# A gated-delta attention core on one Trainium2 core: the state half of y moved ahead, two banks filled in turn by matmul, the keys' preparation moved into the second chunk, two preparation banks in place of four

## The chip, the core and the metric

The kernel runs on one core of one Trainium2 chip. The metric is the time on the device in microseconds (us). Of the core's engines, TensorE (PE) multiplies, VectorE (DVE) and ScalarE (ACT) work element by element, GpSimd (POOL) does the same more slowly, and SyncE (SP) issues most DMAs. TensorE writes only to PSUM, which has eight banks; the granted clock of TensorE is recorded in the profile as a share of 2.4 GHz and stands at 1.00 (2.4 GHz) or 0.50 (1.2 GHz).

## The reference

Three parts run one after the other: a delta-rule attention over 4 x 8 heads, 768 tokens and 48 features, a mixture of eight experts whose shares are normalised in eight rounds, and a bilinear layer.

```python
def _attn_ref(q, k, v, beta):
    k_n = k / (np.linalg.norm(k, axis=-1, keepdims=True) + 1e-06)
    state = np.zeros((B, H, D, D), dtype=np.float32)
    for t in range(S):
        kt, vt, bt = (k_n[:, :, t], v[:, :, t], beta[:, :, t, None])
        y[:, :, t] = np.einsum('bhd,bhde->bhe', q[:, :, t], state)
        v_old = np.einsum('bhde,bhd->bhe', state, kt)
        state = state + bt[:, :, :, None] * np.einsum('bhd,bhe->bhde', kt, vt - v_old)

def _moe_ref(x, w_gate, w1, w2):
    P = np.exp(x @ w_gate - (x @ w_gate).max())
    ...                                  # eight rounds that normalise P
    for e in range(E):
        out += P[:, e:e + 1] * (np.maximum(x @ w1[e], 0.0) @ w2[e])

def _moe2_ref(x, w1, w2, w3, w_out):
    return ((x @ w1) * (x @ w2) @ w3) @ w_out
```

## The kernel before

Only the function attention is touched. It works on the tokens in chunks of 64; two chunks are a group, and a body of the loop handles one group (bodies 0 to 5). The 32 heads are 16 pairs: one head of a pair lies in partitions 0 to 63, the other in 64 to 127. A chunk's 16 pairs fall into two quads of eight, b = 0 and 1, and bank b of PSUM holds what a step makes for quad b.

A chunk c of body g takes five steps on TensorE, each of them 32 matmuls (quad, L762), which the trace shows as 64 records, or 128 for y:

- the residual, k_turned by state; VectorE subtracts it from v (subtract, L563) and writes delta
- the write, t_turned by delta; ScalarE copies it back to delta (L465)
- y, which has two terms in the same place of the bank: q_turned by state, then gates by delta. ScalarE copies y out of the bank (L461)
- the update, k_rows by delta, in the bank that y was just copied from; VectorE adds it to state (update, L569)
- turn_x, which turns y for the experts (L726, L731). GpSimd splits the result into a high and a low part (split_x, L293 and L295)

In each step quad 0 comes first and then quad 1, and each quad waits for its own input alone.

What a group needs beforehand is made in four preparation banks, which are used in turn: for the queries 4 steps that turn (turn_pairs, L627) and 4 of products of keys and queries (L647), for the keys 4 that turn and 4 of gram matrices (grams, L638). ScalarE copies each bank out (L351, L347), and a matmul waits until the bank's step before the last four is copied. A body ends with queries(g + 1) and then keys(g + 2). In a body TensorE also composes the inverse of a 64 x 64 triangle from two 32 x 32 blocks (compose, L714 and L717, with copies at L444 and L446).

VectorE inverts the blocks of the group ahead during the body: take_blocks reads the gram matrices that keys made, invert takes 31 steps of two operations each (L544, L549), and give_blocks turns the result. Between the steps, at numbers that SUBTRACT0, UPDATE0 and SUBTRACT1 hold, it does the subtractions and updates of the body. The updates of chunk 1 come after the last step.

Bodies 0 to 3 also hold folds (L660, L669), 80 pieces of a product of two weight matrices of the bilinear layer. They have no other place in the attention, and are spread over it from chunk 0 of body 0 to the beginning of body 3. Bodies 4 and 5, and most of body 3, have none.

## Time and profile before

| | us |
|---|---|
| time, median of 3 runs | 2347.78 (2346.2 to 2349.28) |
| the profiled execution | 2345.07 |
| its span, first to last instruction | 2343.3 |
| TensorE busy | 2225.7 (95%) |
| VectorE, ScalarE, GpSimd busy | 673.8, 512.7, 473.0 |

The attention, with which the change deals, ends at about 431 us; the experts follow until 2020 us and the bilinear layer until the end. A group of matmuls in the timeline has a start, a duration and a count of records; where TensorE was idle ahead of it, the row ends with the length of that idle time and with what ended it. "issue" there is an idle time for which the profile shows no wait.

### The profile page before, as it was taken

The page shows a single profiled execution, that of the slowest core. Times are in us where ns is not written, and L with a number is a line of the kernel's source. Part 1 is how long each engine was busy: PE and PEld are TensorE (multiplying, and loading weights), DVE is VectorE, ACT ScalarE, POOL GpSimd, SP SyncE. Part 2 cuts the span into 40 slices and gives each one's busy share as a digit, 9 for nine tenths or more (in the row PEclk, how much of TensorE's full clock was granted, in tenths as well). Part 3 has the DMA queues.
Part 4 walks back from the last instruction along what each step waited for, and adds up shares of the span by engine and source line. Part 5 has one row for each costly group of instructions (what it writes and reads, how often), then busy time and mean ns, then how long its engine had stood idle before and what let it go on. Part 6 is the DMA issues. An engine that isn't in the chain of part 4 may idle for free.

```text
span 2343.3 us, 41609 instructions
## 1 busy us (share of the span) xinstructions
PE 2225.7 (95%) x16734; PEld 1865.2 (80%) x16734; DVE 673.8 (29%) x1216; ACT 512.7 (22%) x940; POOL 473.0 (20%) x399
## 2 busy tenths in 40 slices
PE   4899888899999999999999999999999999999996
PEld 4777688688888888888888888888888888788885
DVE  6754564332212222222212222222222222211111
ACT  2334334211211121121121112112112111322221
POOL 1222123200201231031131123013102211422321
PEclk7798877899999999999999999999999999999998
DMA  9344422000100020020001002002000100100000
GB/s 151 60 75 68 67 40 60 28 20 9 48 19 9 13 59 8 6 63 9 9 29 38 9 4 66 5 9 63 9 4 25 47 9 4 54 14 13 13 20 20
DMA packets 159496, 74.94 MB, mean 32 GB/s; under 512 B 128304, under 2 KB 145712, under 8 KB 159408
## 3 DMA queue, kind: packets, MB, share of 16 engines
q1 hardware_dynamic: 157392, 68.91, 13.3%
q10 hardware_dynamic: 2016, 4.72, 0.6%
q8 instruction: 72, 1.18, 0.2%
q14 instruction: 16, 0.13, 0.0%
HBM read 67.22 MB, written 6.39 MB: 31 GB/s over the span
## 4 chain that ended last, share of the span: by engine, by line
PE 77%; DMA 2%; issue 1%; SPq 1%; DVE 0%; ACT 0%; POOL 0%; ACTq 0%; DVEq 0%; POOLq 0%
PE mbank L1091 32%; PE mbank L1105 32%; PE mbank L1262 9%; PE mbank L1277 4%; DMA stage<-in_moe_w_dram 2%; SPq L881 1%; DVE h_lo L995 0%; POOL weights L937 0%; ACT h_hi L969 0%; ACT weights L983 0%; DVE x_lo L1224 0%; DVE stage L1240 0%; DVE scaled L1012 0%; DVEq L840 0%; DVE scaled L1235 0%
## 5 line engine op out<-in xcount | busy, mean ns | idle before, releaser
L1091 PE MATMUL mbank<-x_hi,weights 128*128 x2304 | 712.7, 391 | 13.8 <-DVE h_lo L995 12.3
L1105 PE MATMUL mbank<-h_hi,weights 128*128 128x512 f32 x2304 | 709.5, 389 | 0.0
L995 DVE SCALAR_TENSOR_TENSOR h_lo<-mbank,h_hi 128x512 fp32r<-128x512 f32 x384 | 265.6, 692 | 972.8 <-ACT h_hi L969 972.7
L1091 PEld LDWEIGHTS mbank<-x_hi,weights 128*128 128x128 f32 x2304 | 433.5, 188 | 106.8 <-DVE h_lo L995 11.4
L1105 PEld LDWEIGHTS mbank<-h_hi,weights 128*128 128x128 f32 x2304 | 432.7, 188 | 89.7
L969 ACT ACTIVATE h_hi<-mbank 128x512 fp32r<-128x512 f32 x384 | 229.5, 598 | 1202.9 <-PE mbank L1091 1202.9
L1091 PE MATMUL mbank<-x_lo,weights 128*128 x1152 | 449.7, 390 | 0.0
L1105 PE MATMUL mbank<-h_lo,weights 128*128 128x512 f32 x1152 | 448.2, 389 | 0.0
L933 POOL TENSOR_TENSOR acc<-acc,scaled 128x512 f32 (+1 forms) x126 | 160.2, 1299 | 1009.2 <-DVE scaled L1012 1009.2
L1091 PEld LDWEIGHTS mbank<-x_lo,weights 128*128 128x128 f32 x1152 | 216.9, 188 | 45.5
L1105 PEld LDWEIGHTS mbank<-h_lo,weights 128*128 128x128 f32 x1152 | 216.4, 188 | 45.2
L1262 PE MATMUL mbank<-x_lo,weights 128*128 128x512 f32 x864 | 206.7, 395 | 4.3 <-DVE x_lo L1224 3.5
L1262 PEld LDWEIGHTS mbank<-x_lo,weights 128*128 128x128 f32 x864 | 162.9, 190 | 39.2 <-DVE x_lo L1224 5.4
L1012 DVE TENSOR_TENSOR scaled<-mbank,p_wide 128x512 f32<-128x512 f32 x126 | 79.3, 685 | 205.8 <-PE mbank L1105 205.8
L937 POOL TENSOR_TENSOR weights<-stage,weights 128x384 fp32r<-128x384 f32 x64 | 64.6, 1015 | 237.7 <-issue 129.8
L1171 POOL TENSOR_TENSOR h_lo<-scaled,h_hi 128x512 fp32r<-128x512 f32 x48 | 62.0, 1293 | 208.2 <-ACT h_hi L1196 208.2
L1277 PE MATMUL mbank<-x_hi,h_hi 128*128 128x384 f32 x384 | 98.0, 336 | 0.0
L1235 DVE TENSOR_TENSOR scaled<-mbank,p_wide 128x512 f32<-128x512 f32 x48 | 33.2, 692 | 215.7 <-PE mbank L1262 214.4
L549 DVE TENSOR_TENSOR d_prob<-d_prob,prod 128x31 f32<-128x31 f32 (+15 forms) x186 | 74.4, 400 | 3.3
L1277 PEld LDWEIGHTS mbank<-x_hi,h_hi 128*128 128x128 f32 x384 | 70.3, 188 | 2.8
L544 DVE TENSOR_TENSOR prod<-l_prob,d_prob 128x31 f32<-128x31 f32 (+15 forms) x186 | 69.7, 375 | 6.4
L942 POOL TENSOR_TENSOR weights<-stage,weights 128x384 fp32r<-128x384 f32 x64 | 64.2, 1013 | 8.3 <-ACT weights L988 8.3
(129 smaller groups left out, 1459.0 us busy)
## 6 DMA issues: line engine op xcount, KB each, us to landing
stage<-in_moe_w_dram SPq DMA_DIRECT2D x64, 192.0 KB, 6.9
p_wide<-p_rows SPq DMA_DIRECT2D x48, 256.0 KB, 3.1
stage<-in_moe_w_dram SPq DMA_DIRECT2D x84, 128.0 KB
k_pad<-in_k_dram SPq DMA_DIRECT2D x12, 384.0 KB, 6.7
k_rows<-in_k_dram SPq DMA_DIRECT2D x24, 192.0 KB, 5.0
q_pad<-in_q_dram SPq DMA_DIRECT2D x12, 384.0 KB, 6.8
v_raw<-in_v_dram SPq DMA_DIRECT2D x24, 192.0 KB, 4.5
out_dram<-stage SPq DMA_DIRECT2D x24, 192.0 KB
```

Source lines behind the costliest of these rows:

```text
L544: ins = dve.tensor_tensor(part, l_prob[:, j + 1:, j].unsqueeze(2).to_broadcast(shape), d_prob[:, j, 0:j + 1].unsqueeze(1).to_broadcast(sha ...
L549: step(dve.tensor_tensor(grown, grown, part, ALU.add), 2 * j + 3)
L933: pool.tensor_tensor(tile, tile, scaled[:, k], ALU.add).then_inc(added, 1)
L937: pool.tensor_tensor(w1_lo[:, :, f], stage1[:, :, f % RING], w1_hi[:, :, f].bitcast(F32), ALU.subtract).then_inc(low1, 1)
L942: pool.tensor_tensor(w2_lo[:, f], stage2[:, f % RING], w2_hi[:, f].bitcast(F32), ALU.subtract).then_inc(low2, 1)
L969: act.activation(h_hi[:, f % RING], banks[f % 2][:], ACT.Relu).then_inc(high_h, 1)
L995: dve.scalar_tensor_tensor(h_lo[:, f % RING], banks[f % 2][:], 0.0, h_hi[:, f % RING].bitcast(F32), ALU.max, ALU.subtract).then_inc(low_h, 1)
L1012: dve.tensor_tensor(scaled[:, k], banks[2 + K * s + k][:], p_wide[:, s], ALU.mult).then_inc(scaled_ready, 1)
L1091: mm = pe.matmul(banks[f % 2][:], w[:, k, f], x[:, tile], start=first, stop=(k == K - 1 and x is x_lo))
L1105: mm = pe.matmul(banks[2 + K * s + k][:], w[:, f, cols], h[:, f % RING], start=(f == 0 and w is w2_hi and h is h_hi), stop=(f == FC - 1 an ...
L1262: mm = pe.matmul(bank[:], block, z[:, s, k], start=first, stop=(k == K - 1 and z is z_lo))
L1277: mm = pe.matmul(banks[4 + u][:, 0:DM], h[:, f % RING, cols], w[:, f], start=(f == 0 and h is h_hi and w is u_hi), stop=(f == FC - 1 and h ...
```

## The change

The numbers of the loop's body on TensorE are rewritten:

- y gets banks of its own (2 and 3). Its state term (read_state) comes straight behind the residual, and its delta term (read_delta) keeps the place of y.
- In the residual, the delta term, the update, the grams and the products the two quads alternate by matmul: pair 0 of quad 0, pair 0 of quad 1, pair 1 of quad 0. Both quads then begin when both inputs are there, and both end together. The write keeps its order.
- The update no longer waits for y's copy, since it is in another bank.
- The keys of g + 2 are turned during chunk 1 of body g, two steps ahead of the write and two behind it, and their grams come behind the update of chunk 1. Before, all of keys(g + 2) stood at the end of the body.
- The preparation has two banks, so a matmul waits until the step before the last is copied.
- A fold stands between the first and the second half of compose; before, compose ran in one piece.
- VectorE does its subtractions and updates one or two steps earlier and in neighbouring steps.

```diff
-SUBTRACT0 = (4, 6)
-UPDATE0 = (14, 16)
-SUBTRACT1 = (18, 20)
+SUBTRACT0 = (3, 4)
+UPDATE0 = (13, 14)
+SUBTRACT1 = (17, 18)
...
-        prep_bank, v3_bank, v3o_bank = banks[2:6], banks[6], banks[7]
+        y_bank, prep_bank, v3_bank, v3o_bank = banks[2:4], banks[4:6], banks[6], banks[7]
...
+            def bank(kind, g, i=0):
+                if AT[kind, g, i] >= 2:
+                    pe.wait_ge(copied, AT[kind, g, i] - 1)
+                return bank_of(kind, g, i)
...
+            def products(g, c, par):
+                pe.wait_ge(copied, after("qt", g, TURN - 1))
+                out = [bank("qw", g, QUADS * c + b) for b in range(QUADS)]
+                for i in range(QP):
+                    for b in range(QUADS):
+                        for h in range(2):
+                            slot = c * PAIRS + b * QP + i
+                            mm = pe.matmul(out[b][tokens(h, b), i * CHUNK:(i + 1) * CHUNK], k_turned[par][feats(h), slot],
+                                           q_turned[feats(h), slot], start=True, stop=True)
+                        if i == QP - 1:
+                            mm.then_inc(made, 1)
...
+            def residual(g, c, par):
+                for b in range(QUADS):
+                    pe.wait_ge(state_ready, TURNS * g + QUADS * c + b + 1)
+                for j in range(QP):
+                    for b in range(QUADS):
+                        for h in range(2):
+                            mm = product(banks[b][tokens(h, b)], j, k_turned[par][feats(h), c * PAIRS + b * QP + j],
+                                         state[feats(h), b, j])
+                        if j == QP - 1:
+                            mm.then_inc(resid_done, 1)
...
+            def read_state(g, c):
+                for b in reversed(range(QUADS)):
+                    if GROUP * g + c:
+                        pe.wait_ge(y_ready, TURNS * g + QUADS * c - QUADS + b + 1)
+                    for j in range(QP):
+                        for h in range(2):
+                            mm = product(y_bank[b][HEADS[h]], j, q_turned[feats(h), c * PAIRS + b * QP + j], state[feats(h), b, j],
+                                         start=(j == 0), stop=False)
+                    if b == 1:
+                        mm.then_inc(state_read, 1)
...
+            def read_delta(g, c):
+                pe.wait_ge(masked, GROUP * g + c + 1)
+                pe.wait_ge(state_read, GROUP * g + c + 1)
+                pe.wait_ge(write_ready, TURNS * g + QUADS * c + QUADS)
+                for j in range(QP):
+                    for b in range(QUADS):
+                        for h in range(2):
+                            mm = product(y_bank[b][HEADS[h]], j, gates[tokens(h, b), c * PAIRS + b * QP + j], delta[tokens(h, b), b, j],
+                                         start=False, stop=(j == QP - 1))
...
             def body(g, par, nxt, nxt2):
+                residual(g, 0, par)
+                read_state(g, 0)
                 fill(g, 0)
...
+                residual(g, 1, par)
+                read_state(g, 1)
+                fill(g, 6)
+                if nxt2:
+                    pe.wait_ge(kp_loaded, 32 * (g + 2) + 32)
+                    turn_pairs("kt", g + 2, 0, k_pad)
+                    turn_pairs("kt", g + 2, 1, k_pad)
+                write(g, 1)
+                if nxt2:
+                    turn_pairs("kt", g + 2, 2, k_pad)
+                    turn_pairs("kt", g + 2, 3, k_pad)
+                fill(g, 7)
+                read_delta(g, 1)
+                grow(g, 1)
+                if nxt2:
+                    for c in range(GROUP):
+                        grams(g + 2, c, par)
+                fill(g, 8)
+                turn_x(g, 1)
                 if nxt:
                     queries(g + 1, 1 - par, g)
-                if nxt2:
-                    keys(g + 2, par, g)
```

TensorE, body 3, from the residual of chunk 1 on, before. A name with k_pad or q_pad is a turn, "x8" a count of matmuls; the two terms of y alternate pair by pair in 32 rows, of which the first two and the last two stand here.

```order
369 L762 MATMUL bank<-state,k_turned 64x48 x32
370 L762 MATMUL bank<-delta,t_turned 64x48 x32
371 L762 MATMUL bank<-state,q_turned 64x48 x2
372 L762 MATMUL bank<-delta,gates 64x48 x2
...
401 L762 MATMUL bank<-state,q_turned 64x48 x2
402 L762 MATMUL bank<-delta,gates 64x48 x2
403 L762 MATMUL bank<-delta,k_rows_49 48x48 x32
404 L726 MATMUL bank<-ident,y 128x128 x4
405 L731 MATMUL bank<-ident,y 64x64 x8
406 L627 MATMUL bank<-ident,q_pad 128x128 x16
407 L647 MATMUL bank<-q_turned,k_turned_51 64x64 x64
408 L627 MATMUL bank<-ident,k_pad 128x128 x16
```

The same stretch in the changed kernel, from the same residual to the queries' products:

```order
159 L774 MATMUL bank<-state,k_turned 64x48 x32
160 L774 MATMUL bank<-state,q_turned 64x48 x32
161 L654 MATMUL bank<-ident,k_pad 128x128 x8
162 L774 MATMUL bank<-delta,t_turned 64x48 x32
163 L654 MATMUL bank<-ident,k_pad 128x128 x8
164 L774 MATMUL bank<-delta,gates 64x48 x32
165 L774 MATMUL bank<-delta,k_rows_49 48x48 x32
166 L666 MATMUL bank<-k_turned 32x64 x128
167 L747 MATMUL bank<-ident,y 128x128 x4
168 L752 MATMUL bank<-ident,y 64x64 x8
169 L654 MATMUL bank<-ident,q_pad 128x128 x16
170 L678 MATMUL bank<-q_turned,k_turned_51 64x64 x64
```

Behind the residual now stand the state term and half of the turns of keys, the other half and the grams (L666) are in the chunk, and the queries come last in the body.

TensorE again, the last turns and the products of queries(5), at the end of body 4, before, with the numbers of the banks:

```order
604 L627 MATMUL bank4<-ident,q_pad_54 128x128 x4
605 L627 MATMUL bank5<-ident,q_pad_54 128x128 x4
606 L647 MATMUL bank2<-q_turned,k_turned1 64x64 x16
607 L647 MATMUL bank3<-q_turned,k_turned1 64x64 x16
608 L647 MATMUL bank4<-q_turned,k_turned1 64x64 x16
609 L647 MATMUL bank5<-q_turned,k_turned1 64x64 x16
```

And in the changed kernel:

```order
1049 L654 MATMUL bank4<-ident,q_pad_54 128x128 x4
1050 L654 MATMUL bank5<-ident,q_pad_54 128x128 x4
1051 L678 MATMUL bank4<-q_turned,k_turned1 64x64 x2
1052 L678 MATMUL bank5<-q_turned,k_turned1 64x64 x2
1053 L678 MATMUL bank4<-q_turned,k_turned1 64x64 x2
```

The four banks of products, filled one after the other, have become two rounds in which banks 4 and 5 fill together.

## Rows read from the trace of the kernel before

**Rows 1.** The page: span, engine busy time, granted clock in 40 slices.
```profile
span 2343.3 us, 41609 instructions
PE 2225.7 (95%) x16734; PEld 1865.2 (80%) x16734; DVE 673.8 (29%) x1216; ACT 512.7 (22%) x940; POOL 473.0 (20%) x399
PEclk7798877899999999999999999999999999999998
```

**Rows 2.** Windows of the attention: length, engine busy times (records), granted clock, DMA.
```profile
63.80:91.80 28.00, 23.05 (x523) 21.90 (x524) 18.95 (x43) 10.19 (x20) 5.78 (x4) 0.50 0.30 49
91.80:409.90 318.10, 286.38 (x6760) 241.87 (x6760) 180.71 (x391) 122.58 (x242) 76.10 (x45) 0.85 0.35 63
```

**Rows 3.** Timeline of TensorE, body 0: compose, the beginning of y, what follows it.
```profile
63.80 3.62 PE L714 MATMUL bank<-d_turned,gram 32*32 32x32 f32 x128 [19.23 <-DVE d_blocks L554]
...
78.77 0.42 PE L762 MATMUL bank<-state,q_turned 48*64 48x48 f32 x4
...
85.72 1.12 PE L660 MATMUL bank<-ident,v_sb 128*128 128x128 f32 x4
```

**Rows 4.** Timeline of TensorE: writes of chunk 1 in bodies 2, 3, 4.
```profile
235.50 1.14 PE L762 MATMUL bank<-delta,t_turned 64*64 64x48 f32 x32 [0.97 <-DVE delta L563]
...
304.56 1.95 PE L762 MATMUL bank<-delta,t_turned 64*64 64x48 f32 x32 [2.60 <-DVE delta L563]
...
363.37 1.95 PE L762 MATMUL bank<-delta,t_turned 64*64 64x48 f32 x32 [2.60 <-DVE delta L563]
```

**Rows 5.** Timeline of VectorE ahead of the write at 304.56: update, a long step, subtraction.
```profile
297.63 0.56 DVE L569 TENSOR_TENSOR state<-state,bank 112x384 f32<-112x384 f32 x1 [5.02 <-PE bank L762]
...
301.69 1.91 DVE L549 TENSOR_TENSOR d_prob<-d_prob,prod 128x252 f32<-128x252 f32 x1
...
303.96 0.55 DVE L563 TENSOR_TENSOR delta<-v_raw,bank 128x384 f32<-128x384 f32 x1
```

**Rows 6.** Timeline of GpSimd at that time.
```profile
301.46 1.86 POOL L295 TENSOR_TENSOR x_lo<-x_raw,x_hi 128x768 fp32r<-128x768 f32 x1
```

**Rows 7.** Windows, columns as in Rows 2, before and after the clock falls.
```profile
290.00:303.40 13.40, 11.96 (x292) 10.45 (x290) 8.04 (x16) 3.35 (x10) 3.13 (x2) 1.00 0.05 17
303.40:317.10 13.70, 12.37 (x240) 12.21 (x242) 13.11 (x38) 2.04 (x6) 2.77 (x1) 0.50 0.31 60
...
361.40:375.10 13.70, 11.57 (x220) 11.41 (x221) 12.84 (x30) 2.04 (x6) 3.38 (x2) 0.50 0.33 62
```

**Rows 8.** Timeline of TensorE: products; grams and compose after an idle time.
```profile
114.96 3.95 PE L647 MATMUL bank<-q_turned,k_turned 48*64 48x64 f32 x128
...
128.38 1.90 PE L638 MATMUL bank<-k_turned 48*32 48x64 f32 x91 [2.69 <-issue]
...
209.79 2.18 PE L717 MATMUL bank<-gd,d_blocks 32*32 32x32 f32 x73 [2.37 <-issue]
```

**Rows 9.** Windows, columns as in Rows 2, the first after an idle time in the grams.
```profile
194.20:201.00 6.80, 6.80 (x143) 4.94 (x134) 2.86 (x3) 3.25 (x4) 0.00 (x0) 0.50 0.88 141
...
207.80:214.70 6.90, 4.91 (x77) 3.22 (x77) 2.59 (x6) 2.35 (x4) 0.00 (x0) 0.51 0.03 11
```

**Rows 10.** Timeline of ScalarE: copies out of PSUM.
```profile
19.84 0.59 ACT L347 COPY gram<-bank 128x512 f32<-128x512 f32 x1 [3.72 <-PE bank L638]
...
25.81 0.59 ACT L351 COPY q_turned<-bank 128x512 f32<-128x512 f32 x1 [0.27 <-PE bank L627]
...
148.05 0.48 ACT L465 COPY delta<-bank 128x384 f32<-128x384 f32 x1 [0.46 <-PE bank L762]
...
178.97 2.06 ACT L351 COPY q_turned<-bank 128x512 f32<-128x512 f32 x4
```

**Rows 11.** Timeline of VectorE: the first read of the gram matrices.
```profile
26.56 1.83 DVE L527 STREAM_TRANSPOSE l_prob<-gram 128x1024 f32<-128x1024 f32 x1
```

**Rows 12.** Timelines of GpSimd and TensorE at the end of the attention.
```profile
409.99 0.82 POOL L293 CAST x_hi<-x_raw 128x768 fp32r<-128x768 f32 x1 [7.06 <-ACT x_raw L404]
...
425.21 0.77 PE L741 MATMUL bank<-x_hi,gate_hi 128*128 128x512 f32 x1 [5.01 <-POOL x_lo L295]
```

More of the change, by code:

```diff
@@ L201, in fold, with folds @@
+        FOLD_FROM, FOLD_END = 4, 3 * PLACES + 4
+        def folds(g, place):
+            at = PLACES * g + place - FOLD_FROM
+            first, end = (FOLDS * min(max(i, 0), FOLD_END - FOLD_FROM) // (FOLD_END - FOLD_FROM) for i in (at, at + 1))
+            return range(first, end)
         def fold(u):
@@ L474, in body @@
+                take(g, 7)
+                read(g, 1)
+                high_w(g, (5, 6))
+                if nxt2:
+                    for j in range(WIDE):
+                        wide("kw", g + 2, j, gram[par])
+                take(g, 8)
+                take_x(g, 1)
                 if nxt:
                     queries(g + 1, g)
-                if nxt2:
-                    keys(g + 2, par, g)
             keys(0, 0)
@@ L628, in turn_pairs @@
                 mm.then_inc(made, 1)
-            def grams(at, j, par):
-                out = bank(at, TURN + j)
-                for i in range(8):
-                    for head in HEADS:
-                        feats = slice(head.start, head.start + D)
-                        both = k_turned[par][feats, 8 * j + i].rearrange("q (x t) -> q x t", x=2)
-                        for x in range(2):
-                            rows = slice(head.start + x * BLK, head.start + (x + 1) * BLK)
-                            mm = pe.matmul(out[rows, i * CHUNK:(i + 1) * CHUNK], both[:, x], both[:, ::-1] if x else both,
-                                           start=True, stop=True)
-                mm.then_inc(made, 1)
@@ L672, in make_fold, with fill, keys @@
                         mm.then_inc(v3o_done, 1)
-            def fill(g, step):
-                for u in folds(g, step):
+            def fill(g, place):
+                for u in folds(g, place):
                     make_fold(u)
-            def keys(g, par, during=None):
-                if during is not None:
-                    fill(during, 11)
+            def keys(g, par):
                 pe.wait_ge(kp_loaded, 32 * g + 32)
                 for j in range(TURN):
-                    turn_pairs(at_k(g), j, k_pad)
-                if during is not None:
-                    fill(during, 12)
-                for j in range(WIDE):
-                    pe.wait_ge(copied, at_k(g) + TURN // 2 * (j % 2 + 1))
-                    grams(at_k(g), j, par)
+                    turn_pairs("kt", g, j, k_pad)
+                for c in range(GROUP):
+                    grams(g, c, par)
             def queries(g, par, during=None):
@@ new lines, in queries, with compose @@
+                for c in range(GROUP):
+                    products(g, c, par)
+            def compose(g, n, par):
+                out = bank("t", g, n)
+                for i in range(16):
+                    p = 16 * (n % 2) + i
+                    for head in HEADS:
+                        first = slice(head.start, head.start + BLK)
+                        second = slice(head.start + BLK, head.stop)
+                        if n < 2:
+                            mm = pe.matmul(out[first, i * BLK:(i + 1) * BLK], gram[par][second, p, BLK:], d_turned[second, p],
+                                           start=True, stop=True)
+                        else:
+                            mm = pe.matmul(out[first, i * BLK:(i + 1) * BLK], d_blocks[first, p], gd[first, p],
+                                           start=True, stop=True)
+                mm.then_inc(made, 1)
@@ L745, in back @@
             def back(g):
-                out = bank(AT["back", g], 0)
-                pe.wait_ge(copied, AT["logits", g] + 1)
+                out = bank("back", g)
+                pe.wait_ge(copied, after("logits", g))
                 for u in range(SUB):
@@ new lines, in body @@
+                pe.wait_ge(inv_ready, 2 * g + 2)
+                compose(g, 0, par)
+                compose(g, 1, par)
+                fill(g, 1)
+                pe.wait_ge(copied, after("t", g, 0))
+                compose(g, 2, par)
+                pe.wait_ge(copied, after("t", g, 1))
+                compose(g, 3, par)
+                fill(g, 2)
+                pe.wait_ge(copied, after("t", g, COMPOSE - 1))
+                pe.wait_ge(t_copied, 2 * g + 2)
+                write(g, 0)
```

349 lines of the change are left out of this document (162 added, 187 removed).

## The prediction

> **What bounds the kernel now.** I read the page first. TensorE is busy for 95% of the span, and the other engines for less than a third of it; the clock row shows full speed nearly everywhere but in the first eight slices, and these eight slices are the attention [rows 1]. Next come the windows of the attention. From 91.8 to 409.9 us TensorE is busy for 286.4 of 318.1 us, and its mean clock is 0.85. As the clock has only the levels 1.00 and 0.50, this is (1 - 0.85) x 2 x 318 = 95 us at half clock. From 63.8 to 91.8 us it is 0.50 throughout, with 5 us idle [rows 2]. So the attention is bound by TensorE, and what can be won or lost is of three kinds: idle time of TensorE (32 us in the long window), the clock that follows on idle time, and work that is moved into a time in which TensorE waits anyway. The number of matmuls doesn't change.
>
> I then looked at what TensorE waits for. In the timeline it waits for VectorE ahead of the write of chunk 1, 0.97 us in body 2 and 2.60 us in bodies 3 and 4 [rows 4], and for nothing that the profile shows in the middle of grams and compose (2.69 and 2.37 us, "issue") [rows 8]. What an idle time costs beyond itself stands in the windows: after the 2.60 us at 302 to 304.6 us, TensorE is at half clock for 13.7 us, though it is busy for 12.4 of them, and the same again from 361.4 us [rows 7]. After an idle time in the grams it is 6.8 us, and after the one in compose 6.9 us [rows 9]. All that time ran at 1.00 just before. With TensorE busy, a stretch at half clock loses half its length.
>
> **The pace of a matmul.** The change makes the two banks alternate. The products step takes 3.95 us for 128 records of 64 stationary columns, 31 ns a record, and the grams, with 32 stationary and the same 64 moving columns, 1.90 us for 91, 21 ns with the last one's run-out [rows 8]. Compose, 32 columns wide, takes 28 ns at half clock (3.62 us for 128) [rows 3]. The pace follows the columns that are loaded, in steps that all write two halves of one bank in turn; were the bank the limit, the grams, which move as much as the products, would be as slow as these. I take the alternation at 0 for the pace. What it costs is the overlap of the quads.
>
> **Gains.**
> (a) Body 0. Ahead of its compose TensorE is idle for 19.2 us, waiting for the inverse [rows 3]. The state term, now behind the residual, falls in there. y runs from 78.8 to 85.6 us at half clock, 6.8 us; its state half is 3.4 us. Against it stands a new wait: the delta term needs both quads' delta, and ScalarE's copy of the last takes 0.48 us [rows 10] and starts 0.1 to 0.4 us late, 0.7 us. Gain 2.7 us.
> (b) Chunk 1 of bodies 0 to 2. The state term (half of 3.95 us, as it has the products' pace) stands between the residual and the write and covers the wait, at most 0.97 us each [rows 4]: 2.4 us for the three.
> (c) Chunk 1 of bodies 3 and 4. VectorE needs 6.9 us from the start of the update (297.63) to the end of the first subtraction (304.51), 1.5 us of it because one step took 1.91 us while GpSimd split x [rows 5, 6]; the change leaves four steps between them. Quad 0 used to be updated when half of its step was done, some 0.8 us earlier than both will be now. So the write starts 7.0 us behind the update step and not 6.2. In that time TensorE now has turn_x (1.2), residual and state term (2.0 each) and in body 3 two turns of keys (1.0, as q_turned has 16 in 2 us). It waits some 0.4 us in body 3 and 1.4 us plus 0.7 us for the delta in body 4. The state term is no longer behind the write, which saves 2 us at full clock and 3.4 at half. If the half clock stays, I get 1.7 + 1.4 = 3 us; if it stays away, each body saves the half of 13.7 us that it costs, 6.8, less the 1.4 us by which the gain of the state term is then smaller, 5.4 us, together 11 us. The new idle time of body 4 is long, that of body 3 short, so I take one of the two: 7 us.
> Sum of the gains 12 us, from 8 to 16.
>
> **Costs.**
> (d) Products of queries(1) to queries(5). Both banks fill together and are full together, and the second round needs both. ScalarE takes 0.59 us a copy, and starts 0.1 us behind the matmul [rows 10]: 0.1 + 2 x 0.59 = 1.3 us in which TensorE has nothing. Before, it ran through [rows 8]. 5 x 1.3 = 6.5 us.
> (e) Turns of the queries. With two banks a turn waits for the copy of the one before the last. TensorE takes 0.48 us a turn, ScalarE 0.52 to 0.59 and 0.1 to hand over [rows 10]: 0.3 us each time, 1.5 us. The products then wait for the last copy, 0.9 us, where no fold stands between, in bodies 3 and 4: 1.8 us.
> (f) Grams, four times after the start. The same 1.3 us between the rounds, but here TensorE already stands idle for up to 2.7 us [rows 8], and an idle time that is filled with the other doesn't add. From 0 to 5.2 us; I take 2.0, near the lower end, as the idle time of now is longer than the new wait. Behind the grams turn_x waits 0.7 us in body 3, where no fold covers it.
> (g) Residual of chunk 1. It now needs both updates of VectorE, 2 x 0.56 us with two steps between, 2.1 us, against 1.5 us of turn_x and its neighbour: 0.5 us in bodies 3 and 4, 1.0 us. Elsewhere folds cover it.
> Sum 13.5 us, from 11.5 to 16.7.
> Not on the path: at the start VectorE reads the grams at 26.56 us, and their last copy was done at 20.4 us [rows 10, 11], so a later gram of up to 6 us costs nothing. At the end TensorE waits 5.0 us for GpSimd, which is busy from the x of chunk 0 of body 5 (409.99) to 425.2 us [rows 12]; what chunk 1 of body 5 gains or loses lies below that. SP's loads of k_pad wait for turns that now come earlier, and those of v_raw for the same subtraction as before, with over 15 us until they are read.
>
> **The clock.** This is the largest unknown. The new idle times of 1.3 us stand among small matmuls. The nearest rows are the idle times in grams and compose, behind which the clock was 0.50 for about 7 us [rows 9], and the 0.97 us of body 2, behind which it stayed [rows 4]. At the end of every group there already is a stretch at half clock, over residual and compose; it would begin in the products, some 4 us earlier, and take in the state term, which before ran at full clock in y. Half of 2 us of products plus half of 4 us of state term at half clock is 3.0 us for each of five, 15 us at most, and the grams' stretch, now apart, brings up to 3.4 us for each of four. On the other side the fold inside compose can take away the idle time there with its 6.9 us at half clock in bodies 1 and 2, up to 2 x (2.4 + 3.4) = 12 us. I take 8 us of cost, from -12 to 29.
> Sum: -12 + 13.5 + 8 = 9.5 us on 2345.07, which is 2354.6. The profiled execution lies 2.7 us below the median of the runs, so on the scale of the runs it is 2357.
>
> The Trainium skill speaks against the change here too. In "TensorE: Matmul & The Clock Gate", section "A second HAM failure mode: psum-queue depth-cycling", it says that TensorE which idles briefly between groups of matmuls while it goes round its PSUM banks lets its clock swing between the two levels. By that rule the clock's cost would be near the upper end, 2375 us; the windows behind short idle times agree in part.
>
> **Rivals.**
> (1) Faster. The waits for VectorE are what throttles bodies 3 and 4, and with the state term ahead of the write both stretches of 13.7 us go, while the new gaps of 1.3 us are too short to bring others. Gains 16, costs 11.5, and one idle time in compose with its stretch (6 us) away: -10.5 us, 2337. For it speaks that 0.97 us left the clock alone; against it that body 4 keeps 2 us of idle time. It decides when fewer than two of the five product steps are followed by half clock.
> (2) No change. Most of what is moved is moved from one busy time of TensorE to another, and the half clock keeps its 95 us: -12 + 13.5, 2349.
> (3) Much slower. Each of the five gaps brings 13.7 us at half clock, as behind 2.60 us: 5 x 6.8 less what was there already (about 10), 24 us beside the 1.5: 2373.
> (4) The alternation does change the pace. If two row halves that write one bank wait for each other, the matmuls of now run one by one, and with the banks in turn two could overlap. The residual, the delta term, the update and the products have 64 records in each of twelve chunks, 3072, at 25 to 31 ns, and the grams 1536 at 15 to 21, some 112 us together; half of it would be 56 us, 2292. The grams' pace speaks against it.
> The Trainium skill states that rule in "TensorEngine Tiling (Array Packing)", section "Gotcha 1: PSUM Pressure": different row tiles can't use one PSUM bank at the same time.
>
> **How the numbers follow.** The forecast has 0.45, rival 1 0.17, rival 2 0.22, rival 3 0.13, rival 4 0.03. What a measurement of this kernel can tell from no change is about 0.2%, 4.7 us: faster is below 2343, slower above 2352.5. Rivals 1 and 4 are faster, 0.20. Rival 2 is the same, and so is the lower end of the forecast's own range of 2350 to 2366, for which I take 0.03: 0.25. The rest of the forecast and rival 3 are slower, 0.55. The range of 2336 to 2376 takes in rivals 1 and 3 at their own values and leaves out the far halves of both and rival 4.
>
> **What would show it.** In the trace of the changed kernel: (a) the state term between the residual and compose of body 0, ahead of the idle time; (b, c) no wait of 2.6 us for VectorE ahead of the write of chunk 1 in bodies 3 and 4; (d) an idle time of 1.3 us in the middle of each products step, ended by ScalarE's copy; (f) the same in the grams, or "issue" in its place; the clock in the windows from the last turns of queries to the end of compose, and the mean clock of the attention from 92 us on, 0.85 now, which I expect at 0.82 to 0.84. I am wrong if this mean rises, if the pace of the alternating steps falls below 29 ns a record, or if the products run through.

## The result, and the profile after

| | us |
|---|---|
| before, median of 4 runs | 2347.89 (2346.2 to 2349.28) |
| after, median of 4 runs | 2328.65 (2324.69 to 2334.39) |
| ratio, with its 95% interval | 0.9918 [0.9899, 0.9938] |
| the profiled execution of after, its span | 2334.39, 2332.6 |

The change makes the kernel 19 us faster. The forecast was 9 us slower, and the time lies below its range. The page of after, and the window of the attention from the residual of chunk 1 of body 0 to its end. Every kernel has the same matmuls left from there on, 7085 records. Columns: length; busy time and records of PE, PEld, DVE, ACT, POOL; granted clock, DMA share, GB/s.

```profile
span 2332.6 us, 41591 instructions
PE 2223.2 (95%) x16734; PEld 1861.1 (80%) x16734; DVE 689.1 (30%) x1216; ACT 509.9 (22%) x940; POOL 470.9 (20%) x399
PEclk9799888899999999999999999999999999999998
...
90.48:419.10 328.62, 287.67 (x7085) 242.81 (x7084) 197.02 (x393) 126.86 (x255) 87.85 (x54) 0.89 0.35 62
```

The same window of the kernel before, which began it 3.5 us later and ended its attention 12.8 us later:

```profile
93.96:431.90 337.94, 299.09 (x7085) 253.52 (x7084) 181.22 (x391) 128.81 (x255) 90.07 (x54) 0.85 0.33 60
```

TensorE's idle time, length less busy time, went from 38.9 to 41.0 us: up by 2.1. Its busy time went from 299.1 to 287.7 us, with the same matmuls: down by 11.4. Half clock was (1 - 0.85) x 2 x 338 = 101 us and is now 72. The residual's 64 matmuls take 3.65 us at half clock and 2.07 us at full clock, so 29 us less of half clock are worth at most half of 29, 14.5 us, and less where TensorE is idle in them. That accounts for the 11.4. So this window is shorter because TensorE runs more of it at full clock, and not because it waits less. The other 3.5 us of the 12.8 are won before it, in body 0.

Each window is of one execution. A second one of the changed kernel (after_again, below) has 284.6 us of busy and 41.4 us of idle time in it, so differences of 3 us in such numbers mean little. The rest of the 19 us is not in these two executions, which are 10.7 us apart: that of after is the slowest of its four, and that of before, 2345.07 us, is faster than the four runs in the table. How much a change brings is therefore read from the ratios below, and where it comes from, from the windows.

The waits did move as forecast. TensorE in after: the new gaps in the middle of the products (126.10) and grams (178.92), the write of chunk 1 in bodies 3 and 4 (296.40, without a wait, and 353.18), and the delta term behind a wait for ScalarE (356.23). They answer to [rows 4, 8].

```profile
126.10 2.08 PE L678 MATMUL bank<-q_turned,k_turned 48*64 48x64 f32 x64 [1.15 <-ACT gates L357]
...
178.92 2.36 PE L666 MATMUL bank<-k_turned 48*32 48x64 f32 x128 [1.14 <-ACT gram L357]
...
291.40 2.07 PE L774 MATMUL bank<-state,k_turned 48*64 48x48 f32 x64 [0.19 <-DVE state L596]
293.28 2.06 PE L774 MATMUL bank<-state,q_turned 48*64 48x48 f32 x64
295.27 1.09 PE L654 MATMUL bank<-ident,k_pad 128*128 128x128 f32 x8
296.40 2.38 PE L774 MATMUL bank<-delta,t_turned 64*64 64x48 f32 x64
...
353.18 2.38 PE L774 MATMUL bank<-delta,t_turned 64*64 64x48 f32 x64 [1.06 <-DVE delta L590]
356.23 2.07 PE L774 MATMUL bank<-delta,gates 64*64 64x48 f32 x64 [0.67 <-ACT delta L447]
```

The stretch that answers to [rows 7], chunk 1 of body 3 and what lies ahead of it. Its counterpart was at half clock for 13.7 us; this one is at full clock throughout (10.2 us at half clock follow from 307.7 us on, in the grams and the turns behind them):

```profile
277.00:307.70 30.70, 28.16 (x795) 24.31 (x794) 24.79 (x55) 11.75 (x28) 5.78 (x3) 1.00 0.19 36
```

### The profile page after: what moved, and what is told of

The parts are those of the page before. It is cut to its first block, busy times and chain, and to the rows that moved or that the text cites. A ratio compares the mean times of both kernels' runs of the same rounds, so it can differ in the third digit from the quotient of the medians.

```text
span 2332.6 us, 41591 instructions
## 1 busy us (share of the span) xinstructions
PE 2223.2 (95%) x16734; PEld 1861.1 (80%) x16734; DVE 689.1 (30%) x1216; ACT 509.9 (22%) x940; POOL 470.9 (20%) x399
## 3 DMA queue, kind: packets, MB, share of 16 engines
q1 hardware_dynamic: 157392, 68.91, 13.5%
## 4 chain that ended last, share of the span: by engine, by line
PE 76%; DMA 2%; issue 1%; SPq 1%; DVE 1%; ACT 0%; POOL 0%; ACTq 0%; DVEq 0%; POOLq 0%
PE mbank L1164 32%; PE mbank L1178 31%; PE mbank L1335 8%; PE mbank L1350 4%; DMA stage<-in_moe_w_dram 2%; SPq L954 1%; POOL weights L1010 0%; DVE h_lo L1068 0%; ACT h_hi L1042 0%; DVE x_lo L1297 0%; DMA stage<-v3o 0%; ACT weights L1056 0%; ACT x_hi L1276 0%; DVE stage L1313 0%; ACT x_lo L1260 0%
## 5 line engine op out<-in xcount | busy, mean ns | idle before, releaser
L1164 PE MATMUL mbank<-x_hi,weights 128*128 x2304 | 713.7, 391 | 14.4 <-DVE h_lo L1068 12.8
L576 DVE TENSOR_TENSOR d_prob<-d_prob,prod 128x31 f32<-128x31 f32 (+15 forms) x186 | 84.8, 456 | 3.3
L571 DVE TENSOR_TENSOR prod<-l_prob,d_prob 128x31 f32<-128x31 f32 (+15 forms) x186 | 75.3, 405 | 6.4
```

What stands on the lines that cost most here:

```text
L571: ins = dve.tensor_tensor(part, l_prob[:, j + 1:, j].unsqueeze(2).to_broadcast(shape), d_prob[:, j, 0:j + 1].unsqueeze(1).to_broadcast(sha ...
L576: step(dve.tensor_tensor(grown, grown, part, ALU.add), 2 * j + 3)
L1164: mm = pe.matmul(banks[f % 2][:], w[:, k, f], x[:, tile], start=first, stop=(k == K - 1 and x is x_lo))
```

## The experiments

Two questions: which part of the change brings the gain, and is it idle time or the clock that follows from where matmuls stand. All kernels compute the reference in full. Each was timed in five rounds beside the kernel before, and is told by its ratio to it, since medians of the kernel before shift from 2347.6 to 2350.9 between the sets. The names of the parts: *keys' move* (turns in chunk 1, grams behind its update), *state ahead* (y's own banks, state term behind the residual), *alternation* (the two quads by matmul), *two preparation banks*, *fold inside compose*. "In turn" means one quad after the other, as before. "Idle" and "busy" are TensorE's in the window from the residual of chunk 1 of body 0 to the end of the attention, worked out as above, so they are for the same 7085 matmuls (7085 or 7086 records) in each kernel; "gap" is the idle time in the middle of the products.

| kernel | ratio to before | window begins | ends | idle | busy |
|---|---|---|---|---|---|
| before | 1 | 94.0 | 431.9 | 38.9 | 299.1 |
| after | 0.9918 | 90.5 | 419.1 | 41.0 | 287.7 |
| y_late: state term late | 0.9939 | 92.4 | 422.9 | 43.4 | 287.1 |
| keys_end: keys at the end | 0.9992 | 89.7 | 438.1 | 46.6 | 301.8 |
| all_turn: no alternation | 0.9866 | 89.0 | 403.8 | 32.2 | 282.6 |
| whole: compose in one piece | 0.9940 | 90.0 | 428.5 | 46.3 | 292.2 |
| keys_alone | 0.9911 | 93.9 | 413.1 | 35.8 | 283.4 |
| y_alone | 0.9989 | 89.9 | 435.3 | 36.3 | 309.1 |
| slow_copy | 0.9984 | 90.4 | 432.5 | 41.1 | 301.1 |
| grams_end | 0.9975 | 93.0 | 433.0 | 35.1 | 304.9 |
| block | 0.9945 | 91.9 | 421.4 | 39.4 | 290.1 |
| prep_turn | 0.9872 | 90.0 | 410.4 | 35.3 | 285.1 |
| best: all_turn, queries in chunk 1 | 0.9868 | 89.1 | 407.0 | 35.9 | 282.0 |

### One part undone: the state term

```diff
                 residual(g, 1, par)
-                read_state(g, 1)
...
                 fill(g, 7)
+                read_state(g, 1)
                 read_delta(g, 1)
```

and the same in chunk 0.

> The changed kernel, with the state term of y back directly ahead of its delta term in every chunk; all else as changed. Theory A (the gain comes from the state term: it fills TensorE's wait for the inverse in body 0 and its wait for VectorE ahead of the write in chunk 1): about half or more of the gain of 19 us goes, 2338 to 2346 us, and waits of 2 to 3 us for VectorE are back ahead of the write of chunk 1 in body 4, with half clock behind them. Theory B (the gain comes from the keys, whose turns and grams now stand inside chunk 1 and part the small matmuls): within 5 us of the changed kernel, 2325 to 2333 us.

Measured 2336.38 us, ratio 0.9939 [0.9918, 0.9960], 5 to 7 us slower than after by its two ratios (0.9910 and 0.9918). The two intervals touch, so the size is rough. The wait ahead of the write of body 4 is back, 2.92 us, and with it 13.7 us at half clock (from 350.0 us on); in body 3, with turns ahead of the write, it is 1.90 us, and 3.4 us at half clock follow. TensorE in this kernel:

```profile
352.37 3.65 PE L774 MATMUL bank<-delta,t_turned 64*64 64x48 f32 x64 [2.92 <-DVE delta L590]
```

About 70% of the gain stays without the state term ahead.

### One part undone: the keys

The keys' turns and grams go back to the end of the body, behind the queries.

```diff
                 turn_x(g, 1)
                 if nxt:
                     queries(g + 1, 1 - par, g)
+                if nxt2:
+                    keys(g + 2, par)
```

> The changed kernel, with all of the keys' preparation back behind the queries at the end of a body; all else as changed. Theory B: most of the gain goes, 2340 to 2348 us, and the half clock from 92 us to the end of the attention is back near 95 us (65 us in the changed kernel's profile). Theory A: within 5 us of the changed kernel. In both VectorE waits again some 15 us a group for the gram matrices, which is off the path.

Measured 2348.07 us, 0.9992 [0.9976, 1.0007]. The whole gain is gone, and of it 14.1 us are busy time and 5.6 us idle. This was the first sign that the prediction had missed a part that it hardly priced.

### One part undone: alternation

```diff
-                for i in range(QP):
-                    for b in range(QUADS):
+                for b in range(QUADS):
+                    for i in range(QP):
```

in the residual, delta term, update, grams and products, each quad with its own wait.

> The changed kernel with the quads in turn in the residual, the delta term, the update, the grams and the products (bank 0 whole, then bank 1), each quad waiting for its own input; the state term, the keys' place and two preparation banks as changed. Theory C (the alternation costs the idle times seen in the profile: 1.15 us in each products and grams step, 0.67 us ahead of delta terms): 8 to 12 us of idle time less, 2317 to 2322 us. Theory D (a pair of banks that alternate makes the matmuls quicker): slower than the changed kernel, and records at over 31 ns in the residual. Theory E (the idle time is given back by the clock or by instruction loading): no difference from 2329 us.

Measured 2316.8 us, 0.9866 [0.9842, 0.9890], 10 to 12 us faster than after. In the products the gap is gone; what is left is the wait for the last turned queries. TensorE:

```profile
308.29 4.01 PE L677 MATMUL bank<-q_turned,k_turned 48*64 48x64 f32 x128 [0.67 <-ACT q_turned L361]
```

So alternation is a cost. It didn't change the pace either: the residual takes 2.07 us for 64 records in the kernel before (299.89 us) and in after (291.40 us), 32 ns each. A bank still gets two matmuls in a row, the two heads of a pair; banks that change with every single matmul were not tried.

### One part undone: the fold inside compose

```diff
                 fill(g, 0)
+                fill(g, 1)
                 pe.wait_ge(inv_ready, 2 * g + 2)
                 compose(g, 0, par)
                 compose(g, 1, par)
-                fill(g, 1)
```

> The changed kernel, with compose in one piece again (the fold between its halves goes ahead of it). Theory A and B: within 3 us. If the fold inside compose is what takes away the idle times there (6.9 us at half clock behind each): 5 to 8 us slower, 2334 to 2337 us, with idle times of over 1.6 us in compose in bodies 1 and 2.

Measured 2336.11 us, 0.9940 [0.9920, 0.9960], 5 to 7 us slower than after: in the profile 5.3 us of idle and 4.6 us of busy time. Here too the intervals overlap a little. The idle time is in compose again, where after has 1.84 us at this place. TensorE:

```profile
210.59 0.31 PE L739 MATMUL bank<-gd,d_blocks 32*32 32x32 f32 x2 [3.27 <-issue]
```

### The changed kernel once more, and each half alone

The changed kernel was timed again in the set of the next three, so that they share their runs of the kernel before.

> The changed kernel once more, beside the other runs of this call, so that each can be compared with it in the same hour: 2325 to 2335 us.

Measured 2329.97 us (2322.7 to 2332.65), 0.9910 [0.9892, 0.9927]: the result stands.

Only the keys' move, on the structure of before: four preparation banks, y in one step in the update's banks, all in turn, compose whole, the old numbers for VectorE.

```diff
+                turn_pairs("kt", g + 2, 0, k_pad)
+                turn_pairs("kt", g + 2, 1, k_pad)
                 write(g, 1)
+                turn_pairs("kt", g + 2, 2, k_pad)
+                turn_pairs("kt", g + 2, 3, k_pad)
...
                 grow(g, 1)
+                for c in range(GROUP):
+                    grams(g + 2, c, par)
...
                     queries(g + 1, 1 - par, g)
-                    keys(g + 2, par, g)
```

> One part alone: the structure of the kernel before (four preparation banks, y whole in its old place and bank, quads in turn, compose in one piece, VectorE's old numbers), with only the keys' turns inside chunk 1 and their grams behind its update. Theory B (the keys' move is what brings the gain, by parting the small matmuls and keeping the clock up): 2330 to 2338 us. Theory F (the move only makes good what two banks cost at the old place, where with two banks the keys wait 1.7 us a group for copies): no gain over the kernel before, 2345 to 2352 us.

Measured 2327.07 us, 0.9911 [0.9896, 0.9925]: as much as the whole change, from this one part. Against before the window is shorter by 15.7 us of busy and 3.0 us of idle time. The window, and the waits of bodies 3 (two) and 4 (the last line), TensorE:

```profile
93.88:413.10 319.22, 283.41 (x7085) 243.38 (x7084) 193.84 (x389) 129.11 (x255) 89.33 (x54) 0.89 0.36 64
```

```profile
289.40 1.13 PE L772 MATMUL bank<-delta,t_turned 64*64 64x48 f32 x32 [1.67 <-DVE delta L590]
291.50 1.90 PE L772 MATMUL bank<-delta,t_turned 64*64 64x48 f32 x32 [0.97 <-DVE delta L590]
...
344.01 1.95 PE L772 MATMUL bank<-delta,t_turned 64*64 64x48 f32 x32 [2.60 <-DVE delta L590]
```

In body 3 the wait is 2.64 us in two pieces, as long as the 2.60 us of [rows 4], but what follows is 3.4 us at half clock and no longer 13.7. In body 4, where no keys are left to be put into chunk 1, the wait of 2.60 us has its 13.7 us at half clock as before.

Only y's banks, the state term ahead and two preparation banks; in turn, keys at the end, compose whole, the old numbers.

```diff
-        prep_bank, v3_bank, v3o_bank = banks[2:6], banks[6], banks[7]
+        y_bank, prep_bank, v3_bank, v3o_bank = banks[2:4], banks[4:6], banks[6], banks[7]
...
                 residual(g, 1, par)
+                read_state(g, 1)
```

> The other part alone: y in banks of its own with the state term ahead, and so two preparation banks, quads in turn, keys at the end of the body, compose in one piece, VectorE's old numbers. Theory A: the waits for VectorE and 3 us of body 0 are saved, 8 to 12 us faster than before, about 2338 us. Theory F: the two banks give back 2.5 us a group in turns and copies, 2343 to 2348 us.

Measured 2346.6 us, 0.9989 [0.9977, 1.0000]. Its window:

```profile
89.93:435.30 345.37, 309.12 (x7086) 260.10 (x7085) 176.08 (x396) 130.82 (x254) 89.45 (x53) 0.84 0.32 58
```

It wins 4.0 us ahead of the window, in body 0, and loses them again in it: 2.6 us less idle time than before, 10.0 us more busy time. Beside keys_alone the idle time is nearly the same, 36.3 against 35.8 us, and the busy time is 25.7 us longer. The two do the same work and wait equally long; one has a clock of 0.89, the other 0.84. They differ in more than the keys' place, in y's banks and state term and in the number of preparation banks; what the keys' place does by itself is the 15.7 us of busy time between before and keys_alone.

### The cost of a longer gap

In the changed kernel ScalarE copies each bank of products in eight pieces, to lengthen the gap.

```diff
-                    wide("qw", g, j, gates)
+                    act.wait_ge(made, after("qw", g, j))
+                    for i in range(8):
+                        ins = act.copy(gates[:, 8 * j + i], bank_of("qw", g, j)[:, i * CHUNK:(i + 1) * CHUNK])
+                    ins.then_inc(copied, 1)
```

> The changed kernel, with each of ScalarE's copies of the products (one of 512 columns, 0.59 us) made in eight pieces of 64 columns, some 1.6 to 2 us together; this lengthens TensorE's idle time in the middle of each products step from 1.15 to some 3.5 us, five times on the path. It shows what an idle time there costs beyond itself. If the clock answers only to longer idle times than the 1.15 us of now: 5 x 2.4 = 12 us of idle time, and half clock behind each, 5 x 3 to 6 us more, 2355 to 2370 us. If the idle time costs itself alone: 2341 us.

Measured 2346.66 us, spread from 2334.07 to 2356.35, 0.9984 [0.9964, 1.0003]. The pieces run faster than I had reckoned, so the gap grew from 1.15 to 2.04 us only. TensorE:

```profile
199.89 2.08 PE L681 MATMUL bank<-q_turned,k_turned 48*64 48x64 f32 x64 [2.04 <-ACT gates L380]
```

```profile
90.36:432.50 342.14, 301.09 (x7085) 257.73 (x7084) 198.75 (x393) 135.46 (x395) 87.91 (x54) 0.85 0.33 60
```

Five gaps that are 0.9 us longer, 4.5 us together, cost 17 us. The idle time of the window stays at 41 us, since "issue" shrank by as much, from 12.7 to 8.6 us; the other waits for ScalarE are as they were. What grew is busy time, by 13.4 us. So in this kernel the longer gap costs several times what it is longer by. The gaps of 1.15 us cost about their length: without alternation in the preparation (below), the five and those in the grams, 10 us together, are worth 9 to 11 us.

### Which half of the keys' move

The grams back at the end of the body, the turns left in chunk 1; otherwise keys_alone.

```diff
                     queries(g + 1, 1 - par, g)
+                if nxt2:
+                    for c in range(GROUP):
+                        grams(g + 2, c, par)
```

> The kernel of keys_alone (four preparation banks, y in its old place, only the keys moved), with the grams back at the end of the body, behind the queries' products; only the keys' turns stay inside chunk 1. Theory G (what brings the gain is that the turns, 128 columns wide, part the small matmuls of chunk 1): about 2330 us, as keys_alone. Theory H (what brings it is that the grams no longer run into the residual and compose, three dense runs of small matmuls in a row): the gain goes, 2342 to 2350 us, with half clock from the grams on, over 90 us of it between 92 us and the end of the attention.

Measured 2341.77 us, 0.9975 [0.9965, 0.9985]: 6 of the 21 us that keys_alone gains. Its window of the attention, and the stretch from the grams of body 3 over residual, compose and write of body 4:

```profile
93.00:433.00 340.00, 304.91 (x7086) 260.90 (x7085) 172.84 (x389) 129.19 (x255) 89.44 (x54) 0.83 0.33 60
328.50:349.00 20.50, 18.94 (x521) 18.12 (x516) 13.85 (x34) 9.46 (x15) 2.55 (x2) 0.50 0.07 22
```

And TensorE at its beginning:

```profile
324.18 1.97 PE L667 MATMUL bank<-k_turned 48*32 48x64 f32 x122
328.35 3.56 PE L667 MATMUL bank<-k_turned 48*32 48x64 f32 x127 [2.21 <-issue]
332.18 0.44 PE L667 MATMUL bank<-k_turned 48*32 48x64 f32 x7 [0.26 <-issue]
332.54 3.65 PE L773 MATMUL bank<-state,k_turned 48*64 48x48 f32 x64
```

The clock falls behind the idle time in the grams and stays low over all that follows, though TensorE is busy for 18.9 of 20.5 us. Against keys_alone the idle time is 0.7 us shorter and the busy time 21.5 us longer. The profiled execution took 4 us more than the median; by the ratios the difference between the two kernels is 15 us.

The keys in one block behind the update of chunk 1, so that nothing parts chunk 1.

```diff
                 residual(g, 1, par)
-                turn_pairs("kt", g + 2, 0, k_pad)
...
                 grow(g, 1)
+                keys(g + 2, par)
```

> The kernel of keys_alone, with the keys in one block, turns and grams, directly behind the update of chunk 1; nothing of them parts the steps of chunk 1. Theory H: the gain stays, 2325 to 2335 us. Theory G: it goes, 2340 to 2350 us, and the waits of 2.6 us for VectorE ahead of the write of chunk 1 in bodies 3 and 4 bring back 13.7 us at half clock each.

Measured 2334.48 us, 0.9945 [0.9933, 0.9958]: 13 of the 21 us. The 2.60 us in body 3 are back, and with them the 13.7 us at half clock:

```profile
293.09 1.94 PE L765 MATMUL bank<-delta,t_turned 64*64 64x48 f32 x32 [2.60 <-DVE delta L583]
```

```profile
292.70:306.40 13.70, 13.14 (x256) 12.95 (x256) 13.11 (x37) 2.04 (x6) 2.79 (x1) 0.50 0.32 60
```

So both halves count: taking the keys from the end of the body, where they ran into residual and compose, 13 us, and turns between residual, write and y of chunk 1, another 8. The windows of block and keys_alone put 3.6 us of these 8 down to idle time, since turns ahead of the write fill part of the wait; the rest is clock.

### Alternation, narrowed, and a better kernel

Alternation taken out of grams and products alone.

```diff
-                out = [bank("qw", g, QUADS * c + b) for b in range(QUADS)]
-                for i in range(QP):
-                    for b in range(QUADS):
+                for b in range(QUADS):
+                    out = bank("qw", g, QUADS * c + b)
+                    for i in range(QP):
```

> The changed kernel with only the grams and the products in turn; residual, delta term and update still alternate. Against the changed kernel (2329 us) it saves the 5.7 us ahead of products and the 5.1 us ahead of grams that the profile shows, as far as instruction loading doesn't take their place in the grams. If most of the 12 us that quads in turn gained are from here: 2319 to 2322 us. If the core's steps bring as much: 2323 to 2326 us.

Measured 2318.25 us, 0.9872 [0.9855, 0.9889]. This is nearly all that all_turn brings. Whether the steps of the chunks alternate makes no difference that can be told here.

all_turn, and in body 4, which has no keys, the turns of queries(5) inside chunk 1:

```diff
                 if nxt2:
                     turn_pairs("kt", g + 2, 0, k_pad)
                     turn_pairs("kt", g + 2, 1, k_pad)
+                elif nxt:
+                    turn_pairs("qt", g + 1, 0, q_pad)
+                    turn_pairs("qt", g + 1, 1, q_pad)
```

> A version to beat both: quads in turn everywhere, as in all_turn (2317 us), and in body 4, which has no keys to turn, the queries' turns take their place in chunk 1, two steps ahead of the write and two behind. By the profile of all_turn this covers 0.7 us of wait for VectorE and 1.1 us of waits for copies, and if dense matmuls among small ones keep the clock up, half clock in body 4 and 5 shrinks from 24 us: 2310 to 2316 us. If not, 2315 to 2317 us.

Measured 2319.49 us (2312.95 to 2320.2), 0.9868 [0.9851, 0.9885]: no better than all_turn, and a miss of what I expected. The turns in chunk 1 did what they should, the write of body 4 no longer waits (0.74 us in all_turn). But they are now missing at the end of the body, where they had covered the wait for VectorE's last updates. These come at 355.5 us here and at 355.8 us in all_turn, behind the last steps of invert, so TensorE waits for them ahead of the residual of body 5, 2.16 us in place of 0.34, and half clock lasts for 20.5 us behind it, over state term, compose and write, where all_turn has 10.2 us. TensorE, and its window:

```profile
356.12 2.07 PE L782 MATMUL bank<-state,k_turned 48*64 48x48 f32 x64 [2.16 <-DVE state L605]
```

```profile
358.10:378.60 20.50, 16.99 (x395) 15.96 (x392) 3.04 (x4) 9.79 (x14) 10.90 (x6) 0.50 0.25 80
```

The best version stays all_turn, at 0.9866, which beats both kernels.

## Why the prediction was wrong

**The step that failed** is the clock's. I put it at 8 us of cost, from -12 to 29, beside some 4 us of gain that (c) held: 4 us of cost together. It was 11.4 us of gain in the window, by busy time. So the sign was wrong. The lower bound of the term nearly takes this in, but it stood for the fold inside compose, which whole shows to be 5 to 7 us. I had looked for the clock at the new idle times and at the fold in compose, and costed the keys' move only as a loss: the grams' stretch, now apart, at up to 3.4 us for each of four. This move is the part that brings the gain (keys_alone 0.9911, keys_end 0.9992). The rows for it were there: [rows 9] have half clock from an idle time in the grams up to the residual that followed, and the kernel before has the grams straight ahead of residual and compose at the end of each body. I read the 6.8 us at half clock as the price of that idle time, wherever it stands. grams_end and keys_alone show that the place decides: with the grams there and as much idle time, the kernel is 15 us slower.

**The half clock at the write** ([rows 4, 7]) I put down to the 2.60 us alone. keys_alone waits as long in body 3, with turns ahead of the write and behind it, and has 3.4 us at half clock; block waits 2.60 us without them and has 13.7. So the same sum of idle time has no fixed price. Whether it is the turns or the break into 1.67 and 0.97 us that does it isn't settled: the longest wait in one piece with turns around it is the 1.90 us of y_late, with 3.4 us at half clock, and all waits of 2.6 us and more stand without turns.

**(a)** was right in size: the state term runs at 55.05 us, ahead of compose, and the idle time there fell from 19.23 to 6.02 us. Most of these 13 us is no gain, since the keys of body 1 and the residual of body 0 come later by 6 to 13 us, over gaps of 0.55 to 1.06 us and one of 4.34 us ("issue"); compose starts 1.0 us later than before. What is left is that only the delta term stands behind the write: the residual of chunk 1 starts at 90.48 us and not at 93.96, a gain of 3.5 us where 2.7 were forecast, part of it because full clock comes back at 85.8 us and not at 91.8. TensorE in after:

```profile
53.94 1.41 PE L774 MATMUL bank<-state,k_turned 48*64 48x48 f32 x22 [4.34 <-issue]
55.05 3.72 PE L774 MATMUL bank<-state,q_turned 48*64 48x48 f32 x64
64.78 3.62 PE L736 MATMUL bank<-d_turned,gram 32*32 32x32 f32 x128 [6.02 <-DVE d_blocks L581]
80.46 3.65 PE L774 MATMUL bank<-delta,gates 64*64 64x48 f32 x64 [0.67 <-ACT delta L447]
```

The wait for ScalarE ahead of the delta term, forecast at 0.7 us, is 0.67.

**(b), (c)** came out as forecast in idle time: no wait of note in body 3 (0.4 forecast), 1.06 us and 0.67 us in body 4 (1.4 and 0.7 forecast), and 0.67 us more in body 5. Over the attention the waits for VectorE's delta fell from 7.9 to 1.1 us. I took one of the two stretches of half clock at these writes to go; both went. What is left in that part are 10.2 us from 307.7 us, in grams and turns of body 3, and 10.2 us from 331.6 us, in compose of body 4; from 341.8 to 375.9 us the clock is full.

**(d), (e), (f).** The gap in the products is 1.15 us, forecast 1.3; summed over five bodies 5.7 us, forecast 6.5. The waits for turned queries are 2.5 us, forecast 3.3. The grams have 1.14 to 1.17 us for ScalarE beside 0.89 us of "issue" in body 3, 5.1 us in all for the former, where I took 2.7; against it "issue" fell from 20.1 to 12.7 us over the attention. **(g)** is 0.19 and 0.24 us, forecast 0.5. All told, the waits in the window were forecast at 13.5 us of costs less 5.1 in (b) and (c), +8.4 us, and came to 13.8 less 5.5, +8.3. The windows give +2.1 us of idle time only, because "issue" fell by 7.4 us; the forecast had that in (f) alone, as a lower cost of the grams. That the forecast's +1.5, in which gains of the clock and of body 0 were mixed with waits, lies near this +2.1 is chance.

**Pace.** 0, as forecast, so rival 4 falls for this order, in which a bank still gets the two row halves of a pair in a row. The Trainium skill's rule of "TensorEngine Tiling (Array Packing)", "Gotcha 1: PSUM Pressure", brought no gain by banks that alternate in this way: 2.07 us for 64 records either way.

**The gaps.** That they cost time holds: alternation costs 10 to 12 us, of which 6 to 9 are idle time, and the longer gaps of slow_copy 17 us more. By the Trainium skill's rule in "TensorE: Matmul & The Clock Gate", "A second HAM failure mode: psum-queue depth-cycling", the mean clock would have fallen. For the gaps by themselves slow_copy agrees, in which the mean went from 0.89 to 0.85; for the change as a whole the measurement decides, from 0.85 to 0.89. I had named a rising mean as the sign that I was wrong, and it rose. Rival 1 had the right sign and a small part of the reason: it expected the clock from the state term ahead of the write. Both stretches of 13.7 us did go, and y_late has the one of body 4 back; but state term and two banks alone give 0.9989, and the keys' move alone 0.9911.

**What stays open.** That the placement of the keys decides is shown; why a stretch of half clock ends after 3.4 us in one surrounding and 13.7 us in another is not. In most rows here the long stretches lie over small steps that follow each other (block, grams_end, body 4 of keys_alone and of y_late, body 5 of best), and the short ones over turns (body 3 of keys_alone and of y_late). Two rows don't fit: after keeps half clock for 10.2 us from 307.7 us over the turns of the queries, and the kernel before has 13.7 us of it from 265.9 us on, over a residual with folds ahead of it and behind it. VectorE's earlier numbers, the update that no longer waits for y's copy and alternation on the structure of before were not run alone.

## What to carry to other kernels

Where TensorE's clock falls now and then, compare kernels by two numbers of the same window, idle time and busy time: a reordering that leaves idle time nearly alone can still be worth 16 us of busy time. Let the window begin and end at the same matmuls in both kernels, and count the records in it; from a fixed time on, it holds other work. Price a moved step not only by whom it waits for but by what it stands behind and ahead of. It paid here to put full-width work that has to be done anyway between small matmuls, but not where it had covered a wait for another engine (best). When a change has several parts, run each alone: here one part gave as much as the whole, the state term and the fold in compose were worth some 6 us each beside it, and alternation cost 10 us and more, which used these up.

## What the runs showed of the hardware

- Same matmuls, nearly the same idle time, 26 us apart (keys_alone and y_alone, 35.8 and 36.3 us idle, clock 0.89 and 0.84).
- TensorE at half clock for 20.5 us while busy for 18.9 of them (grams_end), with grams, residual, compose and write.
- Five gaps of 2.04 us in place of 1.15 us cost 17 us, and came with a wider spread: 10 us over 6 runs (2322.7 to 2332.65) against 22 us over 12 (2334.07 to 2356.35).
- Steps of 32 columns stop for "issue", for up to 3.27 us in compose (whole) and 3.92 us in the grams (before, until 266.0 us); one fold between the halves of compose made it 1.84 us at the former place.
